# Router's projection from a transposed copy of w_out in the first preparation, and a second preparation three slots ahead

### What is the reference?

```python
# attention, for each t, per batch and head; a is scaled so that |a| stays under 0.999
mag = np.sqrt(a_re * a_re + a_im * a_im)
scale = np.minimum(mag, 0.999) / (mag + 1e-06)
S_re, S_im = ar * S_re - ai * S_im + outer(k_t, v_t), ar * S_im + ai * S_re
y[t] = q_t @ S_re
# FFN
h = x @ w_in
P = a[0] + a[1] * h + a[2] * h**2 + a[3] * h**3
Q = 1.0 + np.abs(b[0]) * np.abs(h) + np.abs(b[1]) * h**2
x2 = (P / (Q + 1e-06)) @ w_out
# experts
xn = x2 / (np.linalg.norm(x2, axis=-1, keepdims=True) + 1e-06)
en = emb / (np.linalg.norm(emb, axis=-1, keepdims=True) + 1e-06)
logits = xn @ en.T / tau
e = np.argmax(logits, axis=1)
gate = softmax(logits)[e]
out = gate * (relu(x2 @ w1[e]) @ w2[e])
```

### What was edited?

w_out is also handed to the kernel transposed, 384 x 2048. It is loaded into the half of ST that the second unit will use, ahead of the first q and k. The norm of the expert embedding, which followed the first preparation on ScalarE and VectorE, goes ahead of it. TensorE then makes all 16 blocks of the 8 columns in one run of 48 products into one bank, and ScalarE copies them at once, behind its part of the first preparation. The transposes, copies and products in unit 0 are gone. In unit 0 alone the places of the second preparation are moved ahead by three slots: what belonged to slots 0 to 2 is issued ahead of the first attention step, and slot j holds what belonged to slot j + 3.

```diff
+    AHEAD = 3
-        woT = [mt[:, n, 0:DM].rearrange("p (k t) -> p k t", k=KT) for n in range(2)]
+        woT = ST[:, 1, 0:KT * F].rearrange("p (k f) -> p k f", k=KT)
...
             load_decay(0, 0)
-            load_qk(0, 0)
-            load_v(0, 0)
             sp.dma_start(emb_sb[:, :], emb).then_inc(s_ld, 16)
...
+            sp.dma_start(woT, w_out_t.rearrange("(k p) f -> p k f", p=128)).then_inc(s_wt, 16)
+            load_qk(0, 0)
+            load_v(0, 0)
...
# scalar and vector, unit()
+                ahead = 0 if ffn else AHEAD
+                other.until(spot(ahead, BEFORE_A) - 1)
...
-                    other.until(spot(j, BEFORE_A))
+                    other.until(spot(j + ahead, BEFORE_A))
...
-                    if not ffn:
-                        wout_en(2 * j)
-                        wout_en(2 * j + 1)
-                if not ffn:
-                    wout_en(NF)
...
# scalar, opening
-            tables(LOG_EXP)
-            act.wait_ge(s_cb, 1)
-            Alongside(prepare(0, 0)).until(spot(NP, 0))
             act.wait_ge(s_ld, 64)
             f(coef[:, 6:7], coef[:, 5:6], ACT.Abs).then_inc(s_set, 1)
...
             tables(LOG_EXP)
+            act.wait_ge(s_cb, 1)
+            Alongside(prepare(0, 0)).until(spot(NP, 0))
+            act.wait_ge(s_we, 1)
+            f(wout_sb[:, :, DM:DM + E], PB[:, B_H[0], 0:NF * E].rearrange("p (f e) -> p f e", e=E),
+              ACT.Copy).then_inc(s_wn, 1)
...
# vector, opening
-            Alongside(prepare(0, 0)).until(spot(NP, 0))
             dve.wait_ge(s_ld, 64)
...
             V.tensor_copy(enT[:, :, :], PB[:, B_T, 0:KT * E].rearrange("p (k e) -> p k e", k=KT)).then_inc(s_set, 1)
+            Alongside(prepare(0, 0)).until(spot(NP, 0))
...
# tensor
-                    pe.wait_ge(s_wn, NF)
+                    pe.wait_ge(s_wn, 1)
+                    pe.wait_ge(s_wo, 16)
                     pe.wait_ge(s_win, 16)
...
+            def wout_en():
+                pe.wait_ge(s_set, 8)
+                pe.wait_ge(s_wt, 16)
+                for i in range(NF):
                     for k in range(KT):
+                        ins = mm(PB[:, B_H[0], i * E:(i + 1) * E], woT[:, k, i * 128:(i + 1) * 128], enT[:, k, :],
                                  start=(k == 0), stop=(k == KT - 1))
+                ins.then_inc(s_we, 1)
...
+            wout_en()
             units(pe, unit, last_ffn)
```

More of the change, by code:

```diff
@@ L3, with build @@
 from contextlib import ExitStack
-def build(nc, re_t, im_t, q_t, k_t, v_t, v_n, w_in, w_out, ca, cb, emb, tau, w1, w2, out, xs, y_t):
+def build(nc, re_t, im_t, q_t, k_t, v_t, v_n, w_in, w_out, w_out_t, ca, cb, emb, tau, w1, w2, out, xs, y_t):
     fp32 = mybir.dt.float32
@@ L202, in build @@
         s_sq = sem("square_sums")
-        s_wt = sem("wout_T_ready")
-        s_wc = sem("wout_T_copied")
+        s_wt = sem("wout_T_loaded")
         s_we = sem("wout_en_ready")
@@ L703, in unit @@
                         copy_x2(u - 2)
-                    other.until(spot(j, BEFORE_A))
+                    other.until(spot(j + ahead, BEFORE_A))
                     if att:
                         attention(b, h, 2 * j)
-                    other.until(spot(j, AFTER_A))
+                    other.until(spot(j + ahead, AFTER_A))
                     if routes and j == 3:
@@ L713, in unit @@
                         front(u - 1, j)
-                    other.until(spot(j, AFTER_F))
+                    other.until(spot(j + ahead, AFTER_F))
                     if att and 2 * j + 1 < STEPS:
                         attention(b, h, 2 * j + 1)
-                    other.until(spot(j, AFTER_B))
+                    other.until(spot(j + ahead, AFTER_B))
                     if ffn:
                         back(u - 1, j)
-                    other.until(spot(j, AFTER_G))
-                    if not ffn:
-                        wout_en(2 * j)
-                        wout_en(2 * j + 1)
-                if not ffn:
-                    wout_en(NF)
+                    other.until(spot(j + ahead, AFTER_G))
                 if att:
@@ L733, in unit @@
                     load_expert(act, 1, 1)
[L735 to L741, removed]
             def last_ffn():
@@ L1351, in unit @@
                 if isinstance(u, int) and u == 1:
-                    pe.wait_ge(s_wn, NF)
+                    pe.wait_ge(s_wn, 1)
+                    pe.wait_ge(s_wo, 16)
                     pe.wait_ge(s_win, 16)
                 for j in range(NP):
-                    if isinstance(u, int) and u == 0 and j == 0:
-                        pe.wait_ge(s_set, 8)
                     if att and j == 0:
@@ L1390, in last_ffn @@
                 ranks(NU - 1)
[L1392 to L1400, removed]
+            def wout_en():
+                pe.wait_ge(s_set, 8)
+                pe.wait_ge(s_wt, 16)
+                for i in range(NF):
                     for k in range(KT):
-                        ins = mm(PB[:, B_H[1], 0:E], woT[(t - 1) % 2][:, k, :], enT[:, k, :],
+                        ins = mm(PB[:, B_H[0], i * E:(i + 1) * E], woT[:, k, i * 128:(i + 1) * 128], enT[:, k, :],
                                  start=(k == 0), stop=(k == KT - 1))
[L1404 to L1408, removed]
+                ins.then_inc(s_we, 1)
             pe.wait_ge(s_cst, 12)
@@ L1451, in _ @@
                         ins.then_inc(s_ey, 1)
-_INS = ["re_t", "im_t", "q_t", "k_t", "v_t", "v_n", "w_in", "w_out", "ca", "cb", "emb", "tau", "w1", "w2"]
+_INS = ["re_t", "im_t", "q_t", "k_t", "v_t", "v_n", "w_in", "w_out", "w_out_t", "ca", "cb", "emb", "tau", "w1", "w2"]
 def kernel(**inputs):
@@ L1471 @@
         "v_n": np.ascontiguousarray(x["v"].transpose(0, 2, 1, 3)).reshape(B, S, H * D),
-        "w_in": x["moe_w_in"], "w_out": x["moe_w_out"], "ca": x["moe_a"], "cb": x["moe_b"],
+        "w_in": x["moe_w_in"], "w_out": x["moe_w_out"], "w_out_t": x["moe_w_out"].T, "ca": x["moe_a"], "cb": x["moe_b"],
         "emb": x["moe2_expert_emb"], "tau": x["moe2_tau"].reshape(1), "w1": x["moe2_w1"], "w2": x["moe2_w2"],
```

### What does the profiler show before the change?

One profiled execution on the slowest core, in us unless ns is written; L12 is line 12 of the kernel. 1 busy time (PEld: TensorE's weight loads), 2 busy tenths in 40 slices (PEclk: granted clock), 3 DMA queues, 4 the chain that ended last, 5 costly groups with the idle time before them and its releaser, 6 DMA issues.

```text
span 1255.8 us, 15939 instructions
## 1 busy us (share of the span) xinstructions
PE 1109.3 (88%) x5483; PEld 807.0 (64%) x5484; DVE 641.4 (51%) x1084; ACT 558.8 (44%) x760; POOL 164.3 (13%) x113
## 2 busy tenths in 40 slices
PE   0079899999999799999999999895588999999996
PEld 0078766666676466676566666453567788888774
DVE  4736269689789489789599445544011111111110
ACT  4444366687577487677686454553010111110100
POOL 3212002012022012021021000001000000000000
PEclk9999989999999799999899999998799999999998
DMA  9531601601702601702602500300263611111113
GB/s 295 96 74 38 133 1 39 123 12 38 152 1 54 139 1 38 152 1 56 134 2 42 154 1 7 113 1 33 74 219 128 217 38 38 38 38 38 38 31 113
DMA packets 53605, 92.22 MB, mean 73 GB/s; under 512 B 4755, under 2 KB 47780, under 8 KB 53152
## 3 DMA queue, kind: packets, MB, share of 16 engines
q1 hardware_dynamic: 37920, 55.97, 20.5%
q10 hardware_dynamic: 12096, 25.96, 5.9%
q0 software_dynamic: 3520, 9.47, 2.0%
HBM read 61.39 MB, written 12.42 MB: 59 GB/s over the span
## 4 chain that ended last, share of the span: by engine, by line
PE 64%; DVE 18%; issue 6%; ACT 6%; DMA 5%; SPq 1%; ACTq 0%; DVEq 0%; POOL 0%; POOLq 0%
PE PB L1315 16%; PE PB L1439 12%; PE PB L1449 12%; PE PB L1328 10%; PE PB L1234 3%; PE PB L1255 3%; PE PB L1270 2%; DVE mw L1042 2%; DMA ST<-w 2%; DVE mt L1043 2%; PE PB L1266 2%; DVE ST L835 2%; ACT mt L569 2%; PE PB L1285 2%; PE PB L1402 1%
## 5 line engine op out<-in xcount | busy, mean ns | idle before, releaser
L1315 PE MATMUL PB<-xT,win_sb 128*128 128x384 f32 x768 | 278.3, 515 | 12.8 <-DVE mt L1045 12.7
L1328 PE MATMUL PB<-wout_sb,g_sb 128*128 128x392 f32 x768 | 269.0, 500 | 4.6 <-DVE g_sb L1053 4.6
L1315 PEld LDWEIGHTS PB<-xT,win_sb 128*128 128x128 f32 x768 | 149.2, 201 | 112.1 <-issue 17.7
L1328 PEld LDWEIGHTS PB<-wout_sb,g_sb 128*128 128x128 f32 x768 | 144.4, 193 | 101.2 <-DVE g_sb L1053 5.9
L1439 PEld LDWEIGHTS PB<-im_sb,ST 128*128 128x128 f32 x1488 | 174.5, 196 | 18.9 <-DMA ST<-w 10.4
L1439 PE MATMUL PB<-im_sb,ST 128*128 128x128 f32 x1488 | 175.5, 279 | 9.2 <-DMA ST<-w 8.0
L1449 PE MATMUL PB<-ST,tmp 128*128 128x384 f32 x496 | 165.4, 487 | 4.0 <-ACT tmp L569 4.0
L569 ACT ACTIVATE tmp<-PB 128x512 f32<-128x512 f32 x31 | 18.5, 597 | 255.6 <-PE PB L1439 200.4
L1449 PEld LDWEIGHTS PB<-ST,tmp 128*128 128x128 f32 x496 | 91.8, 190 | 62.1 <-issue 4.6
L1042 DVE SCALAR_TENSOR_TENSOR mw<-mw,coef,PB 128x768 f32<-128x768 f32 x64 | 64.6, 1009 | 108.6 <-ACT mt L569 108.6
L569 ACT ACTIVATE mw<-PB,coef 128x768 f32<-128x768 f32 x64 | 57.5, 899 | 122.3 <-PE PB L1315 122.0
(11 more groups left out here) (154 smaller groups left out, 1322.7 us busy)
## 6 DMA issues: line engine op xcount, KB each, us to landing
ST<-w ACTq DMA_DIRECT2D x16, 1536.0 KB, 9.4
ST<-tmp SPq DMA_DIRECT2D x48, 193.5 KB, 5.1
ST<-tmp SPq DMA_DIRECT2D x48, 192.0 KB, 7.9
re_sb<-xs SPq DMA_DIRECT2D x32, 193.0 KB, 2.4
re_sb<-re_t SPq DMA_DIRECT2D x8, 576.0 KB, 5.3
im_sb<-im_t SPq DMA_DIRECT2D x8, 576.0 KB, 6.9
k_sb<-k_t SPq DMA_DIRECT2D x8, 576.0 KB, 5.8
q_sb<-q_t SPq DMA_DIRECT2D x8, 576.0 KB, 7.8
```

Source lines behind the costliest of these rows:

```text
L1315: ins = mm(PB[:, B_H[i % 2], 0:BLK], win_sb[:, k, i * 128:(i + 1) * 128], xT[:, h, k, :], start=(k == 0), stop=(k == KT - 1))
L1328: ins = mm(PB[:, B_X2[t], 0:DM + E], g_sb[:, i % NG, t * 128:(t + 1) * 128], wout_sb[:, i, :], start=(i == 0), stop=(i == NF - 1))
```

### How fast was the old version?

| | |
|---|---|
| median of 3 runs | 1256.26 us (1255.09 to 1258.65) |
| profiled execution | 1257.56 us, span 1255.8 us |
| PE busy | 1109.3 us (88%) |
| DVE busy | 641.4 us (51%) |
| ACT busy | 558.8 us (44%) |
| POOL busy | 164.3 us (13%) |
| mean granted TensorE clock | 0.966 of full speed |

### What did the forecast say?

Nothing was taken to be at a limit before the second unit: first attention 4.7 us later, preparation ending near 107, 30 us of attention left, second unit near 137, 16 us earlier; 1240 us, range 1233 to 1249.

### Faster or slower?

Run time went down by 1.4%.

The kernel after takes 1239.76 us (median of 4 runs, 1234.79 to 1241.52) against 1257.45 us beside it. The ratio is 0.9855, with an interval of 0.9822 to 0.9889: faster by 1.1% to 1.8%. The profiled execution took 1240.54 us, its span is 1238.8 us (1255.8 before).

What follows compares the result with a forecast made beforehand.

Steps and rivals of the forecast that it cites:

- the stretch from the first attention to the second unit: From 66.59 to 153.40, 86.8 us before the change; everything behind it, TensorE's dense work, was expected to shift as a block.
- the setup of the router: Norm of emb on ScalarE, 50.72 to 54.46 before, no longer hidden; with small loads, first attention 4.7 us later, at 71.3.
- the second preparation starts when the first one ends: VectorE starts it at 54.60 plus 4.7; three slots to 75, the rest 32 us to near 107, stacking lands near 122.
- nine attention steps: After the preparation's end: state products, values, increments, transposes and scores, with masks and copies, 30 us; second unit near 137.
- nothing in the stretch is at a limit: Between first attention and second unit, TensorE's pairs wait for ScalarE's copies; ScalarE and VectorE carry the second preparation.
- the strongest way to lose: If the preparation's chain paces unit 0, its 86.8 us stay; setup and the hold by three slots add 8 us: 1264 us.
- the three slots ahead: VectorE's first three slots of the second preparation need about 15 us, to 75, where first scores also arrive.
- its 27 us for the part of the preparation behind the three slots: Rest of a preparation, 27.69 to 54.60 when alone; 32 us with masks and copies of six attention steps.

### Why was the prediction right?

The forecast was 1240 us, measured were 1239.76. What it said, part by part:

- **That the stretch from the first attention to the second unit carries the change, and the rest shifts as a block.** Right. The stretch went from 86.8 to 65.2 us, and the rest took 1102.4 us before and 1102.6 after.
- **That the setup of the router (the norm of the expert embedding), moved ahead of the first preparation, delays the first attention by 4.7 us.** Right, 4.50 us (66.59 to 71.09). It is paid in full: with the small loads that feed it landing later, so that the first step began 6.32 us later, the second unit began 6.31 us later; with those loads issued first, the first step came 2.59 us earlier and the second unit 2.62 us.
- **That the second preparation starts when the first one ends, ends near 107, and has its transfers in near 122, before they are wanted.** Right: VectorE started it at 59.57, its last step starts at 105.99, and the next loads, which wait for those transfers, go out at 117.64, 4 us earlier than said and long before 136.25.
- **That nine attention steps are left then, 30 us, and the second unit starts near 137.** Right: 30.3 us, and 136.25. The sizes were read in the same stretch, where TensorE's groups are nearly twice as long as later (3.65 against 1.99 us).
- **That nothing in the stretch is at a limit.** This was off: TensorE was busy for 75.3 of its 86.8 us. The forecast did not need it, as it counted steps and not shares.
- **That the strongest way to lose was the preparation's chain pacing the unit at 86.8 us, 1264 us.** It did not happen. With the shift alone the preparation ended 27 us earlier and the second unit started 5.2 us later, so TensorE's pairs held the unit. With the pairs gone and no shift, the preparation did end it, at 64.9 us and not at 86.8.

**The main cause of the gain is that the 16 pairs of transposes and products for the router's columns left unit 0.** With the projection and the norm moved and no slot ahead the kernel took 1239.04 us (0.986 of before), and the second unit started at 135.87, against 153.40 before and 136.25 with the whole change. TensorE was busy for 75.3 us of the stretch before and for 43.9 us of it after. The same 8 columns, from the transposed copy, take TensorE 20.62 us where it was idle. With the pairs gone the second preparation got shorter too: from VectorE's first step to its last it took 59.6 us before and 46.4 with the projection and the norm moved alone. No run takes away the pairs' work on TensorE and ScalarE's copies for them one at a time, so how the gain divides between the two is not shown.

What the prediction did not say is that the other half of the change is worth nothing. Its sum walked through the three slots ahead as if they were part of the gain, and never priced them apart. With the shift alone the kernel took 1262.26 us, slower than before (1.0037, 1.0024 to 1.005), as the pairs stayed on TensorE's path (75.9 us busy) and the held attention added waits. With the projection gone the shift trades one end for another: without it the attention is through at 126.4 and TensorE waits 9.45 us for the stacking transfers; with three slots those are in at 117.6, but TensorE waits three times 5.5 to 5.9 us for VectorE and ScalarE and the attention lasts to 136.1. The second unit starts at the later of the two, 135.87 or 136.25. So the two ends of the shift met near 136, and that is chance. One slot ahead gave 134.34 in the trace; the run times (1235.94 us, 0.9812 to 0.9884 of before) do not tell it from three slots.

Also not foreseen, and inside the sum without being seen: the running sum of the phase in the second preparation slowed from 3.28 us to 7.44, since it now ran beside GpSimd's products. The forecast came out even so, by luck in this step, since its 27 us for the part of the preparation behind the three slots were read from the first preparation, which has the same slow sum (7.36 us). By the Trainium skill, SBUF — State Buffer, section "Who interferes with whom", a VectorE operation with both inputs in SBUF contends with GpSimd's reads; the trace agrees in that the sum takes 2.80 us when GpSimd's products are behind it. The same section of the Trainium skill calls the shared ports an exclusive lock. The trace agrees, one instruction at a time: the first of the sum's three steps took 0.98 us, and the other two, started while a product of GpSimd ran, took 3.30 us each and ended 0.8 us behind that product. The products, each started while a step of the sum was unfinished, took 3.19 and 3.27 us against 2.62 for one that ran alone, though spans on GpSimd are rough. Moving the products behind the sum did not give the time back: the subtraction that follows the sum, also with both inputs in SBUF, took 3.65 us in place of 1.36, and the preparation 45.9 us in place of 46.4.

### What carries over to other kernels?

When a change has two parts, price each alone: here one part held all 17 us, and the other (issuing a preparation ahead) only exchanged a wait for transfers against waits inside the attention. Work put ahead of the first step of a serial opening costs its full length (here 4.5 us), even where the engine seems idle. With its inputs loaded first it runs while the large loads are on their way, and what is left is the later issue of these (here 2.0 us). And a step that must end by a certain moment is early enough once its transfers land there: beyond that, pulling it forward took the engines from the work beside it here.

### What did the runs show that was not expected?

Small loads on a second queue landed later, not earlier. Issued at 1.30 to 3.46 us on ScalarE's queue, beside the large loads of the other, they released ScalarE at 15.83; behind the decay's two loads on the same queue at 9.51; ahead of them at 5.39. The transfers view of that run, 0 to 60 us (queue, packets, MB, share of 16 engines):

```profile
q1 hardware_dynamic: 5664, 13.57, 71.9%
q10 hardware_dynamic: 448, 0.02, 0.5%
```

The small loads are 448 packets for 0.02 MB, 28 on each of 16 engines if evenly spread. The same view for 9 to 12 us:

```profile
q1 hardware_dynamic: 150, 1.19, 100.1%
q10 hardware_dynamic: 141, 0.00, 3.0%
```

Here the engines were full and the two queues moved nearly the same number of packets, 141 small ones and 150 large ones; a large one then kept its engine for 0.32 us, an estimate from this row (16 engines for 3 us, over 150). From 3 to 6 us the count was 54 to 512, so the near equality does not hold all the way. The Trainium skill, DMA: Bandwidth & Descriptors, section "Queues, rings and completion order", says that a DMA engine takes turns between its queues, a packet at a time. The rows from 9 to 12 us agree with it, but no run here took the large loads away beside the small ones, so that this alone makes the late landing is not shown.

The same four loads also landed at different times in runs with the same order of issue, which gave first steps at 13.13, 13.27, 13.40 and 14.66 us; as the opening is serial, such a difference goes on to the second unit.
